# First-layer expert weights copied to one fixed place, one loop over all tiles, and a 64-column first layer for tiles of 64 rows or fewer

## What was changed

- There are two slots for w1 and w2. At the start of an expert its w1 is copied to `w1_now`, half by ScalarE and half by GpSimd; a slot is loaded again once its w1 was copied, and its w2 split.
- GpSimd makes the second half of w2_lo, VectorE the first.
- TensorE, like the other engines, has one loop over all tiles. A new table row says for each tile whether it has 64 rows or fewer; TensorE loads it and branches. Such a tile's first layer takes 64 columns of xT, and each 128-column block of w1 as two matmuls of 64 weight columns that write PSUM partitions 0 to 63 and 64 to 127.
- Three more table rows (first tile of an expert for w1, expert number, tile at which its slot is free) are made by VectorE in `make_table`.
- ScalarE's order within a tile: relu and the copy of yT come ahead of the copy of the next rows.

```diff
-    WSLOT = 4
+    WSLOT = 2
...
-        w1s = [sb(f"w1_{i}", [P, DC, F]) for i in range(WSLOT - 1)]
+        w1all = sb("w1all", [P, WSLOT, DC, F])
+        w2all = sb("w2all", [P, WSLOT, FC, D])
...
-        w2all = sb("w2all", [P, WSLOT, FC, D])
-        w1s.append(sb("w1_last", [P, DC, F]))
-        w2s = [w2all[:, i, :, :] for i in range(WSLOT)]
+        w1_now = sb("w1_now", [P, DC, F])
+        w1s0 = w1all[:, 0, :, :]
...
-        T_N, T_CUM, T_PAD, T_ROW, T_SLOT, T_FIRST = range(6)
+        T_N, T_CUM, T_PAD, T_ROW, T_EXPERT, T_FIRST, T_BEGIN, T_HALF = range(8)
+        T_FREE = 2 * E
...
+        def weights_loaded(x):
+            return x * LOAD + (FIRSTLOAD - LOAD)
+        def expert_of(eng, phase, t):
+            return eng.value_load(tabs[phase][0:1, T_EXPERT, ds(t, 1)], min_val=0, max_val=E)
+        def flag_of(eng, phase, row, t):
+            return eng.value_load(tabs[phase][0:1, row, ds(t, 1)], min_val=0, max_val=1)
+        def w1_piece(w, n):
+            return w[:, :, n * (F // 4):(n + 1) * (F // 4)]
...
-                if b < WSLOT - 1:
+                if b < WSLOT:
                     load_quarter_w1(b, u)
-                if b < WSLOT - 2:
                     load_quarter_w2(b, u)
...
+            def load_behind(x, loaded, to, sources, tiles):
+                def load():
+                    sp.dma_start(to[:, (x + WSLOT) % WSLOT, :, :], sources[(x + WSLOT) // E][(x + WSLOT) % E, :, :].rearrange("p (c n) -> p c n", n=to.shape[-1])
+                                 ).then_inc(loaded, 16)
+                if tiles is None:
+                    load()
+                else:
+                    with sp.If(tiles > 0):
+                        load()
+                    with sp.Else():
+                        sp.sem_inc(loaded, 16)
...
-                slot = e % WSLOT
-                done = sp.value_load(tab(phase, T_CUM, e + 1), min_val=0, max_val=NT)
-                if e < WSLOT:
-                    tiles = sp.value_load(tab(phase, T_N, e + WSLOT), min_val=0, max_val=NT)
-                reload(slot, 2 * phase + e // WSLOT + 1)
-                for last in before:
-                    sp.wait_ge(*last)
-                before[:] = [(w2_loaded[slot], FIRSTLOAD + LOAD * (2 * phase + e // WSLOT + 1))]
-                sp.wait_ge(ph[phase].tile_done, done + 1)
-                if e < WSLOT:
-                    sp.sem_inc(carried, 1)
-                    with sp.If(tiles > 0):
-                        load_w(sp, phase, e + WSLOT, slot, 2 * phase + 2)
-                    with sp.Else():
-                        sp.sem_inc(w1_loaded[slot], 16)
-                        sp.sem_inc(w2_loaded[slot], 16)
-                else:
-                    load_w(sp, 1, slot, slot, 3)
+                p, x = ph[phase], E * phase + e
+                free = sp.value_load(tab(phase, T_CUM, T_FREE + e), min_val=FIRSTS, max_val=NT)
+                tiles = sp.value_load(tab(phase, T_N, e + WSLOT), min_val=0, max_val=NT) if e + WSLOT < E else None
+                sp.wait_ge(w1_loaded, weights_loaded(x + 1))
+                if e == 0:
+                    sp.wait_ge(w1_first, FIRSTLOAD)
+                    sp.wait_ge(p.h_ready, 2 * FIRSTS)
+                sp.wait_ge(p.w1_copied, free * 2)
+                sp.sem_inc(carried, 1)
+                sp.wait_ge(p.w1_tail, free * 2)
+                sp.sem_inc(carried, 1)
+                load_behind(x, w1_loaded, w1all, (w1, w1b), tiles)
+                sp.wait_ge(w2_loaded, weights_loaded(x + 1))
+                if e == 0:
+                    sp.wait_ge(w2_first, FIRSTLOAD)
+                sp.wait_ge(p.w2_split, free * 2)
+                sp.sem_inc(carried, 1)
+                sp.wait_ge(p.w2_tail, free * 2)
+                sp.sem_inc(carried, 1)
+                load_behind(x, w2_loaded, w2all, (w2, w2b), tiles)
...
-                if phase == 0:
-                    sp.wait_ge(p.loaded, 16 * (RING - 1))
-                    for u in range(NPAIR):
-                        load_quarter_w2(WSLOT - 2, u)
-                    for u in range(NPAIR):
-                        load_quarter_w1(WSLOT - 1, u)
-                        load_quarter_w2(WSLOT - 1, u)
...
+                def split_w2(t):
+                    first_tile, expert = flag_of(pool, phase, T_FIRST, t), expert_of(pool, phase, t)
+                    with pool.If(first_tile > 0):
+                        for n in range(2, 4):
+                            chunks = slice(2 * n, 2 * n + 2)
+                            pool.wait_ge(p.w2_hi_ready, t * 4 + (n + 1))
+                            carry()
+                            g.tensor_tensor(w2_lo[:, chunks, :].bitcast(f32r).unsqueeze(1), w2all[:, ds(expert & 1, 1), chunks, :],
+                                            w2_hi[:, chunks, :].unsqueeze(1), ALU.subtract).then_inc(p.w2_tail, 1)
+                    with pool.Else():
+                        pool.sem_inc(p.w2_tail, 2)
+                def copy_w1(t):
+                    begins, expert = flag_of(pool, phase, T_BEGIN, t), expert_of(pool, phase, t)
+                    with pool.If(begins > 0):
+                        pool.wait_ge(w1_loaded, weights_loaded(expert + E * phase))
+                        carry()
+                        pool.wait_ge(p.h_ready, t * 2)
+                        carry()
+                        for n in range(2, 4):
+                            g.tensor_copy(w1_piece(w1_now, n), w1all[:, ds(expert & 1, 1), :, n * (F // 4):(n + 1) * (F // 4)].rearrange("p s c f -> p (s c) f")
+                                          ).then_inc(p.w1_tail, 1)
+                    with pool.Else():
+                        pool.sem_inc(p.w1_tail, 2)
...
+                copy_w1(FIRSTS)
                 with pool.If(total > FIRSTS):
                     with pool.Fori(FIRSTS, total) as t:
                         take_row(t, xring[:, ds(t % RING, 1), kept])
                         pool.wait_ge(p.loaded, t * 16 + 16 * (RING - FIRSTS))
                         carry()
                         load_rows(row_of(t + RING), ds(t % RING, 1))
+                        split_w2(t)
+                        copy_w1(t + 1)
                         if phase == 0:
                             scatter_values(t)
...
+                link(vec.tensor_scalar(aux[:, 0:E], n_[:, 0:E], 1.0, None, ALU.min))
+                link(vec.scalar_tensor_tensor(out=aux[:, 0:E], in0=cum_[:, 0:E], scalar=1.0, in1=aux[:, 0:E], op0=ALU.add, op1=ALU.mult))
+                vec.tensor_scalar(tabs[phase][:, T_CUM, T_FREE:T_FREE + E], aux[:, 0:E], float(FIRSTS), None, ALU.add)
                 link(vec.scalar_tensor_tensor(out=tmp[:, 0:E], in0=n_[:, 0:E], scalar=-float(P), in1=onward[:, :],
                                               op0=ALU.mult, op1=ALU.add))
+                link(vec.scalar_tensor_tensor(out=tabs[phase][:, T_HALF, 0:E], in0=pad_[:, 0:E], scalar=float(BLK - 1),
+                                              in1=begun[:, :], op0=ALU.add, op1=ALU.subtract))
+                link(vec.tensor_scalar(tabs[phase][:, T_HALF, 0:E], tabs[phase][:, T_HALF, 0:E], 6, 1, ALU.arith_shift_right, ALU.bitwise_and))
+                link(vec.tensor_copy(odds[:, 0:E], tabs[phase][:, T_HALF, 0:E]))
                 link(vec.tensor_tensor(past[:, :, :], tile_no[:, 0, :].unsqueeze(2).to_broadcast([P, 32, E]),
                                        cum_[:, 1:E + 1].unsqueeze(1).to_broadcast([P, 32, E]), ALU.is_ge))
                 link(vec.tensor_reduce(out=over, in_=past[:, :, :], axis=AX.X, op=ALU.add))
+                link(vec.tensor_tensor(odd[:, :, :], past[:, :, :],
+                                       odds[:, 0:E].unsqueeze(1).to_broadcast([P, 32, E]), ALU.mult))
                 link(vec.tensor_tensor(past[:, :, :], past[:, :, :],
                                        tmp[:, 0:E].unsqueeze(1).to_broadcast([P, 32, E]), ALU.mult))
                 link(vec.tensor_reduce(out=row_, in_=past[:, :, :], axis=AX.X, op=ALU.add))
                                               op0=ALU.add, op1=ALU.add))
                 signal(p.rows_ready, 1)(vec.tensor_scalar(tabs[phase][:, T_ROW, :], row_, float(TAIL), None, ALU.min))
-                link(vec.tensor_copy(tabs[phase][:, T_SLOT, :], over))
+                link(vec.tensor_copy(tabs[phase][:, T_EXPERT, :], over))
                 link(vec.tensor_tensor(tabs[phase][:, T_FIRST, 1:32], over[:, 1:32], over[:, 0:31], ALU.not_equal))
                 link(vec.scalar_tensor_tensor(out=tabs[phase][:, T_FIRST, :], in0=over, scalar=float(E),
                                               in1=tabs[phase][:, T_FIRST, :], op0=ALU.is_lt, op1=ALU.mult))
+                link(vec.tensor_copy(tabs[phase][:, T_BEGIN, :], tabs[phase][:, T_FIRST, :]))
+                link(vec.tensor_scalar(tabs[phase][:, T_BEGIN, FIRSTS:FIRSTS + 1], over[:, FIRSTS:FIRSTS + 1], float(E), None, ALU.is_lt))
                 if phase == 0:
```

(173 more changed lines are left out.)

80 lines of the change are left out of this document (33 added, 47 removed).

## The computation

```python
# attention: B, H, S, D = 4, 8, 576, 64; blocks of 64; then x is (2304, 512)
scores = scale * np.matmul(q, k.transpose(0, 1, 3, 2))
scores = np.where(block_i >= block_j, scores, -1000000000.0)
attn_out = softmax(scores) @ v
# layer 1: E = 8 experts, D = 512, F = 1024, capacity = 576
expert_idx = np.argmax(x @ w_gate, axis=1)
h = np.maximum(disp[e] @ w1[e], 0.0)
out[i] = gate_w[i] * (h @ w2[e])[pos[i]]    # rows beyond the capacity: 0
# layer 2: rows with x @ w_skip > 0 only
y[mask] = gate_w[mask, None] * (np.maximum(xc[mask] @ w1[e], 0.0) @ w2[e])
out[do_compute] = xc + y
```

## Where the time went without the edit

| what | value |
|---|---|
| time, median of 3 (lowest to highest) | 663.04 us (662.81 to 664.57) |
| profiled execution | 663.4 us, span 661.8 us |
| TensorE matmul busy | 642.2 us (97%) |
| TensorE weight load busy | 561.3 us (85%) |
| VectorE busy | 370.6 us (56%) |
| ScalarE busy | 268.5 us (41%) |
| GpSimd busy | 214.9 us (32%) |
| chain that ended last | PE 82%, DVE 7%, DMA 4%, issue 3% |
| HBM read, written | 83.96 MB, 28.63 MB |

### One profiled run, no edit

One profiled execution on the slowest core, in us unless ns is written; L12 is line 12 of the kernel. 1 busy time (PEld: TensorE's weight loads), 2 busy tenths in 40 slices (PEclk: granted clock), 3 DMA queues, 4 the chain that ended last, 5 costly groups with the idle time before them and its releaser, 6 DMA issues.

```text
span 661.8 us, 16469 instructions
## 1 busy us (share of the span) xinstructions
PE 642.2 (97%) x5360; PEld 561.3 (85%) x5361; DVE 370.6 (56%) x1033; ACT 268.5 (41%) x657; POOL 214.9 (32%) x336
## 2 busy tenths in 40 slices
PE   7999999999999999999999999999999999999997
PEld 6788777777778888999888889987889998999996
DVE  4887998997887533377444366335611561411144
ACT  4676666666652122255221144224121542321142
POOL 6654457457340322232222223221212321121112
PEclk7999999999999999999999999999999999999999
DMA  7845747536321658113511078850482789411101
GB/s 245 216 160 169 263 152 225 185 122 198 113 75 52 173 182 311 33 39 105 222 32 32 32 285 323 348 222 35 149 326 66 301 327 370 160 48 48 32 18 35
DMA packets 30621, 106.38 MB, mean 161 GB/s; under 512 B 7214, under 2 KB 7726, under 8 KB 28017
## 3 DMA queue, kind: packets, MB, share of 16 engines
q1 hardware_dynamic: 20512, 81.55, 34.8%
q0 software_dynamic: 8912, 22.36, 10.2%
q10 hardware_dynamic: 1152, 1.87, 0.9%
HBM read 83.96 MB, written 28.63 MB: 170 GB/s over the span
## 4 chain that ended last, share of the span: by engine, by line
PE 82%; DVE 7%; DMA 4%; issue 3%; POOL 2%; ACT 1%; ACTq 0%; POOLq 0%; DVEq 0%
PE ps L1567 32%; PE ps L1575 25%; PE ps L1472 6%; PE ps L1416 5%; PE ps L1447 4%; PE ps L1479 3%; DVE negmax L827 2%; DMA rows<-queue 2%; PE ps L1539 2%; PE ps L1407 2%; PE ps L1545 1%; PE ps L1440 1%; PE ps L1553 1%; DMA queue<-pad 1%; ACT probs L1242 1%
## 5 line engine op out<-in xcount | busy, mean ns | idle before, releaser
L1567 PE MATMUL ps<-xT,w 128*128 128x128 f32 x1344 | 159.5, 276 | 1.2 <-issue 1.0
L1567 PEld LDWEIGHTS ps<-xT,w 128*128 128x128 f32 x1344 | 155.2, 192 | 5.0 <-issue 3.0
L1575 PE MATMUL ps<-w_hi,hT_hi 128*128 128x512 f32 x256 | 104.6, 409 | 1.2 <-DVE hT_lo L1096 1.2
L1575 PE MATMUL ps<-w_lo,hT_hi 128*128 128x512 f32 x256 | 100.3, 392 | 0.0
L1575 PE MATMUL ps<-w_hi,hT_lo 128*128 128x512 f32 x256 | 99.9, 390 | 0.0
L1242 ACT ACTIVATE probs<-ps,negmax 128x128 f32<-128x128 f32 (+3 forms) x128 | 66.1, 525 | 50.6 <-DVE negmax L827 50.5
L1567 PE MATMUL ps<-xT,w_last 128*128 128x128 f32 x704 | 86.3, 277 | 0.0
L1567 PEld LDWEIGHTS ps<-xT,w_last 128*128 128x128 f32 x704 | 82.3, 192 | 3.0 <-issue 2.2
L1308 ACT ACTIVATE hT_hi<-ps 128x512 fp32r<-128x512 f32 x64 | 38.0, 593 | 115.1 <-PE ps L1567 115.1
L1096 DVE SCALAR_TENSOR_TENSOR hT_lo<-ps,hT_hi 128x512 fp32r<-128x512 f32 x64 | 44.2, 691 | 63.2 <-ACT hT_hi L1308 60.3
L544 POOL DMA_INDIRECT out<-xs,idxo x32 | 37.4, 1168 | 110.7 <-DVE xs L1129 103.2
(11 more groups left out here) (190 smaller groups left out, 964.7 us busy)
## 6 DMA issues: line engine op xcount, KB each, us to landing
w2all<-in_moe_w SPq DMA_DIRECT2D x10, 2048.0 KB, 13.3
w<-in_moe_w SPq DMA_DIRECT2D x7, 2048.0 KB, 8.3
rows<-queue POOLq DMA_DIRECT2D x36, 257.0 KB, 3.0
w2all<-in_moe_w SPq DMA_DIRECT2D x16, 512.0 KB, 6.9
w<-in_moe_w SPq DMA_DIRECT2D x12, 512.0 KB, 4.7
w_last<-in_moe_w SPq DMA_DIRECT2D x3, 2048.0 KB, 9.2
vn<-in_v SPq DMA_DIRECT2D x16, 320.0 KB, 3.1
out<-pad SPq DMA_DIRECT2D x4, 1152.0 KB, 7.8
```

What stands on the lines that cost most here:

```text
L1567: last = mm(hTp[j // 4][:, j % 4, :], w1s[slot][:, c, j * P:(j + 1) * P], xT[:, c, :], start=(c == 0), stop=(c == DC - 1))
L1575: last = mm(yp, h_[:, j, :].bitcast(f32r), w_[:, j, :].bitcast(f32r), start=(j + n == 0), stop=(j == FC - 1 and n == 2))
```

## Forecast, written ahead of the run

TensorE was taken to bound both MoE phases, so only shorter TensorE work or new TensorE waits move the end. Sum: 663 - 15.8 (short tiles) + 7.5 (added waits) = 655 us, between 647 and 664.

## Timing with the edit

New time over old: 1.0553, so slower.

The changed kernel takes 699.37 us (median of 4 runs, 697.43 to 704.29) against 663.13 us for the kernel before (662.81 to 664.57). The ratio is 1.0553 (95% interval 1.0496 to 1.0611): 36 us slower. The profiled execution has a span of 702.7 us against 661.8 us; it is the longest of the four, so the profile shows 41 us more where the medians show 36.

The account below looks back on a forecast made before the run.

Parts of the forecast that it names:

- GpSimd's later remainders: First layer of full first tiles of experts: GpSimd's later w2 remainders may cost 1 us.
- 4 and 2.5 us: Loop entries: table operations 2.5 us plus w1 copies 1.5 us in phase 0; 1 us plus 1.5 us in phase 1.
- A short tile saves 3.2 us: First layer, tiles of 64 rows or fewer: 7.5 us becomes about 4.3 us; four last tiles give 12.8 us.
- 15.8 us: Short first layers, total saving: 12.8 us from four last tiles of experts and 3 us from three first tiles.
- Three short first tiles save 1 us each: Short tiles that begin an expert: ScalarE's w2 splits and GpSimd's late remainder leave 1 us each, 3 us.
- The forecast's own counter-case: Expert starts: GpSimd's work or the per-tile flag load stalls TensorE 1 to 2 us each, 672 us; slower given 0.13.
- Ten more table operations cost 2.5 us in phase 0 and 1 us in phase 1, the w1 copies 1.5 us in each phase: VectorE's table ahead of the first tile's result, 2.5 and perhaps 1 us; ScalarE's w1 copies before tile 2, 1.5 us each phase.
- The flag and branch should be hidden while the second layer drains: TensorE's per-tile flag load and branch: hidden while the second layer drains, no cost counted.
- Two slots suffice, since they are refilled an expert ahead: Weight slots for w1 and w2: two are enough because refilled an expert ahead, no cost counted.

## Review

### Why the prediction was wrong

The prediction was 655 us, 8 us faster; the kernel takes 699.4 us, 36 us slower. The main cause is that half of each w2_lo, the remainder of the second-layer weights, is made by GpSimd and no longer by VectorE. With that part alone undone, so that VectorE makes w2_lo, the changed kernel takes 679.7 us, 20 us less. With that part alone done to the kernel before, it takes 714.5 us, 51 us more. The step of the prediction that failed is therefore the term for GpSimd's later remainders, put at 1 us: the first tiles of the eleven experts lost 31.1 us. The second cause is the entry of the two loops, tiles 1 and 2 of phase 0 and the same two of phase 1 (18 and 19), which lost 6.6 and 14.9 us, where 4 and 2.5 us were forecast. There the table, the w1 copies, and TensorE's wait of 10.6 us for code lie together. How much waits for code can cost is seen where the kernel before gets the short form's code in each of its four slots and never executes it: 717.0 us, 53 us more. Point by point:

- **A short tile saves 3.2 us.** Right, with half a microsecond too much in phase 0. The forecast read it from P.V in attention, which had the same shape; against a usual full tile a short last one takes 2.7 us less in phase 0 and 3.1 to 3.2 us less in phase 1. The Trainium skill's page "TensorEngine Tiling (Array Packing)", section Overview, gives up to 2x where the free dimension is 64 or less; here the 64 records of half a short tile's first layer took 2.02 us, and the 32 of half a full one's 3.57 us, a factor of 1.8. As a whole the form is worth 12 us in the changed kernel (709.2 us without it, ratios 1.0733 and 1.0553), where 15.8 us were forecast.
- **Three short first tiles save 1 us each.** Wrong. They took 2.0 to 3.0 us longer than before. GpSimd's part in w2_lo is not all of it: with w2_lo back on VectorE they still took 1.5 to 3.0 us longer. Which of the changes does that was not taken apart; in the repaired version of 660.2 us one of the three (tile 6) is level with the kernel before and another (tile 21) still takes 2.9 us longer.
- **GpSimd's later remainders may cost 1 us over the full first tiles.** This term was mis-sized by the most: the eight full first tiles lost 23.7 us, and only 1.8 us with w2_lo back on VectorE. The duration was not the error (2.8 us forecast for each subtraction, 2.37 measured). Two effects were left out. GpSimd reaches the subtraction only after its copies, scatters and row load, so that TensorE waited 11.9 us for it in all. And while it runs, VectorE's operations with two inputs in SBUF do not finish: router operations of 0.17 us took up to 2.36 us, and TensorE waited 9.7 us in all for the router's one-hot rows behind them. No run separates the two; phase 1 has no router, and its six expert starts lost 12.8 us of the 31.1. The forecast's own counter-case, stalls of 1 to 2 us at a time and 672 us, named this engine, but any slower time had been given a chance of 0.13, and 672 us was itself too low.
- **Ten more table operations cost 2.5 us in phase 0 and 1 us in phase 1, the w1 copies 1.5 us in each phase.** The places were right, and so was the size of the table in phase 0: the transposes waited 1.9 us for the first result, and with part of the table moved behind that result this wait was gone. The rest was too low. Tiles 1 and 2 of phase 0 lost 6.6 us. In phase 1 the same two tiles lost 14.9 us.
- **The flag and branch should be hidden while the second layer drains.** True inside the loop, where full tiles take 14.46 and 13.07 us in both kernels. False at the entry of phase 1's loop: the branch jumps over the short form's 256 matmuls and weight loads, and TensorE stood still for 10.6 us. Without the short form that wait was 2.4 us, and its releaser was ScalarE's w1 copy.
- **Two slots suffice, since they are refilled an expert ahead.** No tile waited long for its own weights, but the refill of expert 1 of phase 1, which has no rows, put 4 MB on the queues at 501 us, beside the 257 KB row loads for which GpSimd waits (its longest wait for one was 7.5 us) before it copies w1, and ahead of the packet of code. Sending that load later, alone, left the time the same (698.7 us). Putting the full form first in the code, alone, left tiles 18 and 19 as long as they were (41.4 us, then waiting for GpSimd's w1 copy) and cost 5.9 us in tile 2 of phase 0 (706.0 us in all).

That the wait at the entry is for code is an inference, but the DMA records bear it out. The profile shows no releaser for it, and it depends on whether and where the short form stands in the code. The changed kernel's queue of 16 KB instruction packets was silent from 482.5 to 514.5 us; then one 16 KB packet went from 514.7 to 515.6, as the second load of weights landed (514.8), and TensorE went on 1.5 us later. With that load sent later the packet went from 511.6 to 512.6, and TensorE went on 1.5 us later again. Without the short form there was neither packet nor wait without a releaser. In the kernel before with the never executed code the four longest waits also end 1.4 to 1.5 us after a packet ended. Not shown are which engine a packet is for, and when it was asked for; so how the 53 us of that kernel split between fetching and the weight loads ahead of it stays open. The changed kernel moves 24 such packets and the kernel before 28, so its longer code is no general cost there. The wait of 3.8 us ahead of tile 2 of phase 0 has no such packet before it and is not explained by it.

The parts could be repaired. With w2_lo on VectorE, the w1 copies on ScalarE (expert 0's in its idle time), the last table operations behind the first result, the phase-1 load later, and no load for an expert without rows, the kernel takes 660.2 us, ratio 0.9951 (0.9927 to 0.9976), half a per cent faster. The short form is worth 5.6 us in it: the same kernel without the form takes 666.1 us, ratio 1.0036.

### What to carry to other kernels

Before moving work from VectorE to GpSimd because VectorE is busy (56% here) and GpSimd is not, look at what small operations VectorE does in that window and whether TensorE waits for their result: an operation of 0.17 us can become one of 2.4 us. Count a second form of a loop body as code that has to arrive, and place it so that the first pass does not jump over it while megabytes of weights are in flight: TensorE stood still for 10.6 us there. Where two waits end at the same point, undo both in one run before judging either.

### What the runs showed of the hardware that was not expected

- A VectorE operation with both inputs in SBUF (0.17 us alone) ended only with the GpSimd subtraction that ran beside it (2.26 and 2.07 us at one expert start), while a reduction and operations with one input in SBUF beside it took their usual 0.15 to 0.22 us. The Trainium skill, "SBUF — State Buffer", section "Who interferes with whom", says that `tensor_tensor` with both inputs in SBUF contends with GpSimd's reads and that `tensor_reduce` on trn2 never does; the trace agrees, with 2.26 us and 0.16 us.
- The instruction queue moves packets of 16 KB (0.90 MB in 55). With four loop bodies per phase made longer by a form that never ran there were 55 in place of 28, and single waits of TensorE reached 18.6 us. Where TensorE stood still for 10.6 us, the packet took 1.0 us and began 8.1 us into the wait. The Trainium skill, "Advanced Engine Details and Errata", section "ISA Cache", gives lines of 16 KB, 256 instructions; the packet size agrees. The capacity that it states for TensorE was not measured here.
- After 10.6 us of idle time the granted clock was 0.50 (1.2 GHz), and the 32 matmuls of half a first layer took 6.4 us (517.11 to 523.54, where ScalarE's relu begins) in place of 3.7.
- A subtraction of 128x1024 elements took 2.37 us on GpSimd and 1.27 us on VectorE; a copy of that size took 1.0 us on either ScalarE or GpSimd.
